# Attention, a gated channel stage and a token-mixing stage: attention in nine 64-query chunks for a pair of heads

**Trace summary.** How to read it: one execution, slowest core, us unless ns; L and a number is a source line. 1 busy time by engine, 2 the same in 40 slices (tenths; PEclk the granted TensorE clock), 3 DMA queues, 4 the chain that set the end, 5 groups by cost and what they waited for, 6 DMA issues and landing times.

```text
span 856.4 us, 15520 instructions
## 1 busy us (share of the span) xinstructions
PE 822.5 (96%) x5424; PEld 752.1 (88%) x5424; DVE 394.0 (46%) x737; ACT 269.9 (32%) x691; POOL 290.3 (34%) x217
## 2 busy tenths in 40 slices
PE   2999999998899999999999969999999999999998
PEld 2777887786889898989898969999999999999998
DVE  6777787775755455545467253121222312122220
ACT  1677767776332323232220412220100102010010
POOL 5767877872544433443443970000000000000000
PEclk9999999999899999999999969999999999999999
DMA  9465556640200000000003400000000000000000
GB/s 212 109 167 137 139 140 158 168 113 15 85 1 0 0 0 0 0 0 0 0 0 147 148 1 0 0 1 1 37 0 37 0 23 13 0 37 0 37 0 37
DMA packets 27427, 42.03 MB, mean 49 GB/s; under 512 B 3216, under 2 KB 14224, under 8 KB 27408
## 3 DMA queue, kind: packets, MB, share of 16 engines
q1 hardware_dynamic: 27408, 41.79, 17.7%
HBM read 37.06 MB, written 4.72 MB: 49 GB/s over the span
## 4 chain that ended last, share of the span: by engine, by line
PE 84%; DVE 6%; issue 4%; ACT 2%; DMA 2%; SPq 1%; DVEq 0%; POOL 0%; ACTq 0%
PE PS L331 70%; PE PS L412 4%; PE PS L374 3%; PE PS L351 3%; DMA KR<-in_kT 2%; PE PS L386 2%; PE PS L519 2%; DVE NMAX L588 2%; DVE QS L571 1%; DVE XSH L775 1%; ACT PR L863 1%; ACT PT_LAST L880 1%; SPq L256 1%; DVE XSL L777 0%; ACT PT_ODD L880 0%
## 5 line engine op out<-in xcount | busy, mean ns | idle before, releaser
L976 ACT ACTIVATE HH<-PS 128x384 fp32r<-128x384 f32 x72 | 35.4, 492 | 239.1 <-PE PS L331 239.1
L331 PE MATMUL PS<-UH,C_HI 128*128 128x384 f32 x288 | 96.2, 334 | 0.0
L331 PE MATMUL PS<-UL,C_HI 128*128 128x384 f32 x288 | 96.2, 334 | 0.0
L331 PE MATMUL PS<-UH,C_LO 128*128 128x384 f32 x288 | 96.2, 334 | 0.0
L331 PE MATMUL PS<-HL,C_HI 128*128 128x384 f32 x288 | 96.2, 334 | 0.0
L331 PE MATMUL PS<-HH,C_LO 128*128 128x384 f32 x288 | 96.2, 334 | 0.0
L331 PE MATMUL PS<-HH,C_HI 128*128 128x384 f32 x288 | 96.2, 334 | 0.0
L828 DVE SCALAR_TENSOR_TENSOR HL<-PS,HH 128x384 fp32r<-128x384 f32 x72 | 40.1, 557 | 120.2 <-ACT HH L976 120.2
L351 PE MATMUL PS<-KH,QS 128*128 128x128 f32 (+1 forms) x192 | 71.4, 379 | 15.3 <-DVE IDR L702 15.1
L588 DVE TENSOR_REDUCE NMAX<-PS 128x1 f32<-128x128 f32 (+2 forms) x144 | 71.0, 514 | 27.5 <-PE PS L351 17.9
L982 POOL TENSOR_TENSOR K2L<-RB,K2H 128x384 fp32r<-128x384 f32 x48 | 49.3, 1027 | 75.9 <-ACT K2H L931 75.9
(11 more groups left out here) (118 smaller groups left out, 1946.4 us busy)
## 6 DMA issues: line engine op xcount, KB each, us to landing
QR<-in_qT SPq DMA_DIRECT2D x32, 288.0 KB, 4.3
KR<-in_kT SPq DMA_DIRECT2D x32, 288.0 KB, 5.4
C_RAW<-in_w_c SPq DMA_DIRECT2D x2, 3072.0 KB, 10.8
VB<-in_v SPq DMA_DIRECT2D x16, 256.0 KB, 2.7
out<-XU SPq DMA_DIRECT2D x5, 768.0 KB, 3.3
WKR_RAW<-in_w_kr SPq DMA_DIRECT2D x8, 384.0 KB, 5.7
WV_RAW<-in_w_v SPq DMA_DIRECT2D x8, 256.0 KB, 5.7
T_RAW<-in_w_t SPq DMA_DIRECT2D x8, 128.0 KB, 2.2
```

The costliest lines, as they stand in the source:

```text
L331: last = nc.tensor.matmul(o, a, b, start=start and i == 0, stop=stop and i == n - 1)
L976: nc.scalar.activation(HH[:, f, :], PS[:, f % 3, 0:TILE], ACT.Relu).then_inc(h_hi, 1)
```

**Old kernel.**

- time, median of 3: 859.15 us (856.13 to 859.19)
- the profiled execution: 858.25 us, span 856.4 us
- PE busy: 822.5 us (96%)
- DVE, ACT, POOL busy: 394.0, 269.9, 290.3 us
- chain that ended last: PE 84%, DVE 6%, issue 4%, ACT 2%, DMA 2%
- first matmul: at 15.14 us
- first matmul of the channel stage: at 222.75 us

**Task.**

```python
# attention: B, H, S, D = 4, 8, 576, 64, causal by blocks of 64
scores = (q @ k.T) / sqrt(D);  mask = block_i >= block_j
attn = exp(where(mask, scores, -1e9) - max);  attn = attn / (attn.sum(-1) + 1e-9)
x = (attn @ v) -> (4, 576, 512)
# channel stage, d_ff = 1024
xk, xr = mu * x + (1 - mu) * x_prev
x = sigmoid(xr @ w_r) * (relu(xk @ w_k) ** 2 @ w_v)
# token and channel mixing
u = x + (relu(x.T @ w_tok1) @ w_tok2).T          # 576 -> 256 -> 576 tokens
out = u + relu(u @ w_ch1) @ w_ch2                # 512 -> 1536 -> 512
```

**Patch.**

- Attention goes in nine chunks for a pair: 64 queries of head 0 and the same 64 of head 1 are the 128 columns of a block-diagonal query operand (zeros come with it from memory), and the keys of both heads lie on 128 partitions. Chunk j is 64 (j + 1) keys wide, so no mask is needed. A chunk's product is of three matmuls (the product of the two low parts is no longer computed).
- The probabilities are turned in eight groups. TensorE works on pair n and on the scores of pair n + 1.
- The sums are turned by one matmul, VectorE takes the reciprocals on 9 partitions, and they go through a DRAM tensor and back into both halves of SPREAD by DMA.
- Keys are scaled instead of queries, on GpSimd but for the first pair; the first pair's query cast is ScalarE's, and its exponential table is called for early. CST with the mask is gone.
- VectorE's step has maxima, reciprocal sums, keep_front, keep_back and the query cast of the pair after next in one order; weights_hi comes at the end of every second step.
- In token mixing the split of the next group's x moves from ahead of AL n = 2 and n = 4 to behind n = 3 and n = 5.

The core of the diff (removed lines are shown only where the listing above doesn't make them plain; the queues of turns, values and starting counts follow the new counts):

```diff
+NB = S // BLOCK
+def width(j):
+    return BLOCK * (j + 1)
+GROUPS = ((0, 1), (2, 3), (4,), (5,), (6,), (7,), (8,), (8,))
+FOLLOWING = ((0, 1), (2, 3), (4,), (5,), (6,), (7,), (), (8,))
...
+            def inverses(it, s):
+                pair = it * 2 + s
+                sp.wait_ge(rinv_done, pair + 1)
+                sp.wait_ge(x_back_done, pair - 1 + XB_FREE)
+                sp.dma_start(inverse[s].rearrange("h (j q) -> j h q", q=BLOCK),
+                             RINV[0:NB, :].rearrange("p (h q) -> p h q", h=2)).then_inc(inverse_out, 16)
+                sp.wait_ge(inverse_out, pair * 16 + 16)
+                for h in range(2):
+                    sp.dma_start(SPREAD[s][DH * h:DH * h + DH, :],
+                                 inverse[s, h:h + 1, :].to_broadcast([DH, S])).then_inc(spread_in[s], 16)
...
+            with sp.Fori(1, PAIRS // 2 - 1) as it:
+                next_keys_queries(it, 1)
+                values(it - 1, 1)
+                inverses(it - 1, 0)
+                next_keys_queries(it + 1, 0)
+                values(it, 0)
+                inverses(it - 1, 1)
                 weights(it)
...
+            def scores(it, s, j):
+                if j == 0:
+                    pair = it * 2 + s
+                    if later(it) or s:
+                        pe.wait_ge(key_lo, pair)
+                    else:
+                        pe.wait_ge(first_key_lo, 1)
+                    pe.wait_ge(q_lo, pair + 1)
+                pe.wait_ge(exp_done, count(it, s, j) - (2 if j in (0, 1, 2, 8) else 3) + E_FREE)
+                w, bank = width(j), bank_of(s, j)
                 for c, (lo, hi) in enumerate([(0, w)] if w <= 512 else [(0, w // 2), (w // 2, w)]):
+                    for n, (q, k) in enumerate(((QH, KH), (QH, KL), (QL, KH))):
+                        last = nc.tensor.matmul(PS[:, bank + c, 0:hi - lo], q[:, s, j, :, :].rearrange("p h q -> p (h q)"),
+                                                k[:, s, lo:hi], start=n == 0, stop=n == 2)
                 last.then_inc(s_ready, 1)
...
+            def turn(it, s, g):
+                n = turn_count(it, s, g)
+                pe.wait_ge(exp_done, count(it, s, GROUPS[g][-1]) + 1 + E_FREE)
+                pe.wait_ge(pt_ready, n - 1 + PT_FREE)
+                if g < 2:
+                    blocks = [(j, b) for b in range(g + 1) for j in GROUPS[g]]
+                elif g < 6:
+                    blocks = [(g + 2, b) for b in range((g + 2) // 2 + 1)]
                 else:
+                    blocks = [(8, b) for b in (range(4) if g == 6 else (4,))]
+                for n, (j, b) in enumerate(blocks):
+                    first = POFF[j] + P * b
+                    last = nc.tensor.matmul(PS[:, 4 + g % 2, P * n:P * n + P], PR[:, first:first + P],
                                             IDF[:, :], is_transpose=True, start=True, stop=True)
                 last.then_inc(t_ready, 1)
...
+            def turn_sums(it, s):
+                pair = it * 2 + s
+                pe.wait_ge(exp_done, pair * 9 + 9 + E_FREE)
+                pe.wait_ge(x_back_done, pair - 1 + XB_FREE)
+                nc.tensor.matmul(PS[0:NB, 7, 2 * P:3 * P], SUM[:, s, 0:NB], IDF[:, :], start=True, stop=True).then_inc(sums_turned, 1)
+            def weigh_front(it, s):
+                pair = it * 2 + s
+                pe.wait_ge(v_in[s], it * 32 + 32)
+                pe.wait_ge(x_front_done, pair * 3 + XF_FREE)
+                pe.wait_ge(pt_ready, turn_count(it, s, 3) + 1 + PT_FREE)
+                for b in range(3):
+                    turned = PT[:, 6 * P * b:4 * P * b + 6 * P].rearrange("p (j h q) -> p j h q", h=2, q=BLOCK)
                     for h in range(2):
+                        last = nc.tensor.matmul(PS[DH * h:DH * h + DH, 6, P * b:3 * P], VB[:, s, b, DH * h:DH * h + DH],
+                                                turned[:, :, h, :], start=b == 0, stop=b == 2)
+                last.then_inc(pv_done, 1)
+            def weigh_back(it, s):
                 pair = it * 2 + s
+                pe.wait_ge(x_back_done, pair + XB_FREE)
+                pe.wait_ge(pt_ready, turn_count(it, s, 7) + 1 + PT_FREE)
+                for b in range(NCH):
+                    first = P * (14 + 3 * b)
+                    turned = PT[:, first:first + (3 * P if b < 4 else P)].rearrange("p (j h q) -> p j h q", h=2, q=BLOCK)
                     for h in range(2):
...
-                dve.wait_ge(exp_done, n * 9 + E_FREE)
-                nc.vector.tensor_scalar(SUMG[:, s, 0:9], SUM[:, s, 0:9], 1e-9, 0.0, ALU.add, ALU.add,
-                                        accum_out=SUMG[:, s, 9:10]).then_inc(guard_done, 1)
+                dve.wait_ge(sums_turned, n)
+                if later(it) or s:
+                    dve.wait_ge(inverse_out, n * 16 - 16)
+                nc.vector.tensor_scalar(SUMG[0:NB, :], PS[0:NB, 7, 2 * P:3 * P], 1e-9, None, ALU.add).then_inc(guard_done, 1)
                 dve.wait_ge(guard_done, n)
-                nc.vector.reciprocal(RINV[:, s, 0:9], SUMG[:, s, 0:9]).then_inc(rinv_done, 1)
...
+            def step(it, s, before, more, casts):
+                nxt, then = ahead(it, s, 1), ahead(it, s, 2)
+                for j in range(NB):
+                    if more:
+                        maximum(*nxt, j)
+                    if j == 3:
+                        inverse_sums(it, s)
+                    if j == 4 and before:
+                        keep_front(*before)
+                    if j == 5 and before:
                         keep_back(*before)
+                    if casts and j == 6:
+                        queries_hi(*then)
+                if s:
                     weights_hi(it)
...
+            dve.wait_ge(k_in[0], 16)
+            nc.vector.tensor_scalar(KH[:, 0, :], KR[:, 0, :], DH ** -0.5, None, ALU.mult).then_inc(first_key_hi, 1)
+            dve.wait_ge(first_key_hi, 1)
+            nc.vector.scalar_tensor_tensor(out=KL[:, 0, :], in0=KR[:, 0, :], scalar=DH ** -0.5, in1=KH[:, 0, :].bitcast(F32),
+                                           op0=ALU.mult, op1=ALU.subtract).then_inc(first_key_lo, 1)
+            dve.wait_ge(q_hi, 1)
+            nc.vector.tensor_tensor(QL[:, 0, :, :, :], QR[:, 0, :, :, :], QH[:, 0, :, :, :].bitcast(F32),
+                                    ALU.subtract).then_inc(q_lo, 1)
             dve.wait_ge(const_in, 16)
+            nc.vector.tensor_copy(IDR[:, :], IDF[:, :]).then_inc(const_ready, 1)
+            for j in range(NB):
+                maximum(0, 0, j)
+                if j == 2:
+                    queries_hi(0, 1)
...
             for n in range(8):
                 m = n % 2
-                if n == 2:
-                    dve.wait_ge(u_ready, 8)
-                    split_x(1, range(4))
-                if n == 4:
-                    dve.wait_ge(u_ready, 16)
-                    split_x(1, range(4, GCH))
                 dve.wait_ge(a_hi, n + 1)
                 nc.vector.scalar_tensor_tensor(out=AL[:, m, :], in0=PS[:, m, :], scalar=0.0, in1=AH[:, m, :].bitcast(F32),
                                                op0=ALU.max, op1=ALU.subtract).then_inc(a_lo, 1)
+                if n == 3:
+                    dve.wait_ge(u_ready, 8)
+                    split_x(1, range(4))
+                    dve.wait_ge(u_ready, 16)
+                    split_x(1, range(4, 5))
+                if n == 5:
+                    split_x(1, range(5, GCH))
...
+            def step(it, s, more):
+                for g in range(8):
+                    if g < 7:
+                        keep_turned(it, s, g + 1)
+                    elif more:
+                        keep_turned(*ahead(it, s, 1), 0)
+                    if more:
+                        for j in FOLLOWING[g + 1] if g == 6 else () if g == 7 else FOLLOWING[g]:
+                            exponentials(*ahead(it, s, 1), j)
                     else:
+                        mixed_hi(0, [g])
...
+            nc.scalar.activation(SUM[:, 0, 9:10], NMAX[:, 9:10], ACT.Exp)
+            act.wait_ge(q_in[0], 16)
+            nc.scalar.copy(QH[:, 0, :, :, :], QR[:, 0, :, :, :]).then_inc(q_hi, 1)
...
+            def keys(it, s):
+                pair = it * 2 + s
+                pool.wait_ge(k_in[s], it * 16 + 16)
+                if later(it):
+                    pool.wait_ge(s_ready, pair * 9 - 9)
+                by = EIGHTH[:, 0:1].to_broadcast([P, S])
+                nc.gpsimd.tensor_tensor(KH[:, s, :], KR[:, s, :], by, ALU.mult).then_inc(key_hi, 1)
+                pool.wait_ge(key_hi, pair)
+                nc.gpsimd.tensor_tensor(KR[:, s, :], KR[:, s, :], by, ALU.mult).then_inc(key_scaled, 1)
+                pool.wait_ge(key_scaled, pair)
+                low(KL[:, s, :], KR[:, s, :], KH[:, s, :], key_lo)
+            def queries_lo(it, s):
+                pool.wait_ge(q_hi, it * 2 + s + 1)
+                low(QL[:, s, :, :, :], QR[:, s, :, :, :], QH[:, s, :, :, :], q_lo)
...
+    def apart(a):
```

(276 more changed lines are left out.)

188 lines of the change are left out of this document (57 added, 131 removed).

**Estimate beforehand.** TensorE was taken to bound the kernel. Savings of 12 us in attention, 4 at the start and 9 in token mixing, less 1 at the hand-over, gave -24 us from 858: 834 us, range 822 to 846.

**After the run.** The edit cost 5.0% of the run time.

The changed kernel takes 900.41 us (898.89 to 901.3, four runs) against 857.64 us: slower, ratio 1.0499, 95% interval 1.0466 to 1.0533. The profiled execution has a span of 897.1 us, 40.7 us over the 856.4 us of before.

What follows compares the result with a forecast made beforehand.

Steps and rivals of the forecast that it cites:

- What leaves TensorE's stream leaves the time, unless the new dependences open gaps.: Attention: TensorE is busy 176.07 of 178.98 us, so work removed from it should shorten the kernel unless new waits appear.
- strongest case for a slower kernel: Attention: scores, maximum, exponential and turn cost 2.5 us of gaps per pair, 38 us, about 873 us; slower had chance 0.03.
- 0.8 us per pair: Attention: net saving after giving back part of the removed TensorE work to waits; 12 us over 15 pairs.
- the sums and the third chunk waiting for the widest exponential: Attention: both wait within the same pair, covered only by two turns and two short chunks; takes back part of the saving.
- 1.2 to 1.4 us of work forecast: Attention, per pair: less TensorE work from spreading matmuls and weighing the back in ten matmuls, not eighteen; scores about even.
- The spreading matmuls: Attention, per pair: ten go, their groups costing 0.71 and 0.50 us; one transposition of the sums, about 0.3 us, replaces them.
- The start: Before the first matmul: smaller casts, ScalarE's query cast and no mask cast start it at about 11, not 15.1; 4 us.
- Token mixing: AL coming before VectorE's splits of the next group saves 6 us of TensorE wait and 3 us of clock, 9 in all.
- The hand-over: From attention to the channel stage: may lose 1 us, because weights_hi now sits ahead of the first mix.

**Why the prediction was wrong.**

**The main cause.** One order in one queue. The change moved the casts WKR_HI and WV_HI (the high parts of the channel stage's weights) from the middle of VectorE's work for a loop to the end of it, behind the last maximum. In GpSimd's queue the low parts of the weights, which need these casts, still stood ahead of QL, the low part of the odd pair's queries. So every second pair's queries stood behind a weight split that could not begin until TensorE had run out of scores. The scores waited 7.3 us for QL seven times; with seven short waits of 0.5 us the wait for QL is 54.6 us in all. With only these two calls of GpSimd swapped, the queries first, the kernel took 836.86 us instead of 900.41, the waits fell to 7.1 us in all, and the change became 2.2% faster than before instead of 5.0% slower. With only the casts put half a loop earlier it took 840.58 us. With only the casts put late in the kernel before, that one went from 855.91 to 929.42 us, in one run. The Trainium skill says the same of the queues in "TensorE: Matmul & The Clock Gate", section "Architectural detail: the array is 16× 32×32, not 1× 128×128": ScalarE and VectorE take their instructions strictly in order, and each of GpSimd's cores does. The trace agrees: GpSimd sat idle 9.06 us ahead of the weights' low part, and for the last 4 of them QH, which is all that QL needs, was ready.

**The clock behind the gaps.** Swapping the two calls saved 63.6 us, of which 54.6 - 7.1 = 47.5 us are waits. The other 16 us were lost behind the gaps: the pair behind a long wait took 14.4 and 13.5 us in turn, where each pair takes 11.69 us with the calls swapped (each of these has one short wait of 0.5 us in it). That is 2.3 us more on average, and 7 x 2.3 is 16 us. The pairs between took as long as with the calls swapped. From 142 to 146 us TensorE was busy all the time at a granted clock of 0.51, the lower of its two levels (1.2 GHz), after 7.4 us in which it had been busy 0.1 us, and from 146 us on the clock was 1.00 again. Behind every second gap the half clock lasted 6 us, which is why the pairs there took longer; why it did wasn't found. The same page of the Trainium skill, section "What's actually happening", has the lower clock as the default that activity lifts; the rows agree.

**"What leaves TensorE's stream leaves the time, unless the new dependences open gaps."** The prediction looked for such gaps only where a pair's own chain runs: scores, maximum, exponential, turn. It never asked in which order the helper engines feed the next pair. This is the step that failed: the wait of the scores for the queries' low part, with the lower clock behind it, stood at nothing in the sum and cost 64 us. It even named the moved casts, and priced them at 1 us, once, at the hand-over to the channel stage; inside the loop they cost seven times 9 us, 63.6 us in all. Its strongest case for a slower kernel was the tight chain of scores, maximum, exponential and turn at 2.5 us per pair, 873 us (its own 834 and 38 make 872). That chain was harmless: up to the last pair, with the calls swapped, TensorE waited 0.7 us for ScalarE.

**Attention without the fault.** 0.8 us per pair, 12 us for 15 pairs, were forecast. With the calls swapped a pair takes 11.69 us against 12.15 us before (the same turn comes again 24.3 us later, two pairs on), 0.46 us less, 7 us in all. What came back was not what the prediction had named, the sums and the third chunk waiting for the widest exponential: each of 14 pairs waits 0.5 us for QL, since the queries' cast comes behind the seventh maximum and GpSimd needs 2.66 us for the low part. Without this wait a pair would gain 1.0 us, against 1.2 to 1.4 us of work forecast. The spreading matmuls did go, as forecast: one turn of the sums takes 0.32 us, from its start to the next work, where two groups of spreading matmuls took 0.71 and about 0.43 us. From the first matmul to the last pair's first turn the run with the calls swapped gained 10 us (180.8 against 190.8 us), the rest of it while the pipeline filled, which I haven't taken apart further.

**The start.** 4 us were forecast, with the first matmul at about 11 us. It came at 7.89 us, 7.3 us sooner. The low part of the queries was made by VectorE in 1.36 us, and no mask was converted, which had taken VectorE 2.40 us. The forecast didn't count that the keys, now asked for first, are there at 3.6 us instead of 8.9 us, so that their casts are done before the queries land at 5.1 us. The 7.3 us are not certain: in the profile with the weight casts half a loop earlier, whose start is the same code, the queries landed at 7.5 us and the first matmul came at 11.02 us.

**Token mixing.** 9 us were forecast, 6 of wait and 3 of clock, because AL, for which TensorE waited 7.1 us, now comes ahead of the splits of the next group's tokens. The stretch from the channel stage on shrank by 8.8 us, and the new order alone, in the kernel before, took the time from 855.91 to 849.8 us and the profiled span down by 8.2 us. In that run TensorE's idle time from the channel stage on fell by 5.8 us and its busy time by 3.1 us. Right in mechanism, and in size within 3 us.

**The hand-over.** 1 us was allowed. From the last pair's first turn to the channel stage it takes 19.8 us with the calls swapped and 16.8 us before, so 3 us. TensorE's longest wait there is 5.4 us, for ScalarE's copy of a turned block, which stands behind casts of mixed tokens in ScalarE's order. The last weight split has a part in it: with the casts half a loop earlier it comes 0.9 instead of 4.6 us behind that first turn, the same stretch took 18.4 us, and its longest wait was 2.9 us. So about 1.4 of the 3 us hang on the place of the split; the rest wasn't separated.

Without the fault the sum stands at 836.9 us, 3 us above the 834 us that were forecast. It comes so near partly because misses cancel: the start gave 3 us more than forecast, attention 2 us less, and the hand-over cost 2 us more. One term that was missing, of 64 us, decided.

**What to carry to other kernels.**

When a change moves an operation on one engine, follow it through every in-order queue that waits for it, and look at what stands behind the waiting instruction there: the cost is that instruction's delay and not the moved one's length. An engine at 30% busy that shows a long idle time while its consumer waits may have the wrong order and not too much work; compare when its operands were ready with when it began. Before calling a restructured kernel slower, try it with its queues reordered: here two swapped calls were worth 64 us, where the whole change with the right order gained 19 us (855.91 to 836.86 us).

**What was not expected of the hardware.**

- A gap of TensorE costs more than its length. Waits of 7.3 us were followed by 4 and 6 us in turn at half the clock, which cost 16 us for seven such gaps on top of 47.5 us of waits.
- VectorE's cast of 768 columns takes 0.55 us with GpSimd idle and 1.41 us while GpSimd works on the keys; the one of 512 columns 0.42 and 1.36 us. In token mixing, beside GpSimd's work, a cast of 512 columns took 2.6 us in the kernel before. The Trainium skill, "GPSIMD Engine Reference", section "1. Specifications", has GpSimd share its SBUF interfaces with VectorE, and names contention with VectorE instructions that run in a 2-port mode or have two SBUF inputs. The longer times agree with the sharing; in which mode these casts ran, no run shows. The runs do show that moving a cast in time can triple it (0.42 to 1.36 us).
- The reciprocals' way over a DRAM tensor (the queue waited 22.0 us for its 16 stores, 1.4 us each, and a load back landed after 2.9 us) never showed up in a wait of TensorE: the values are wanted a whole pair later.
